# The end of a pair of token blocks in another order, with C21 and the gates' factors in PSUM

**Trace summary.** One profiled execution on the slowest core, in us unless ns is written; L12 is line 12 of the kernel. 1 busy time (PEld: TensorE's weight loads), 2 busy tenths in 40 slices (PEclk: granted clock), 3 DMA queues, 4 the chain that ended last, 5 costly groups with the idle time before them and its releaser, 6 DMA issues.

```text
span 2618.0 us, 38013 instructions
## 1 busy us (share of the span) xinstructions
PE 2554.0 (98%) x14418; PEld 2103.1 (80%) x14418; DVE 1559.1 (60%) x2293; ACT 994.5 (38%) x1722; POOL 1640.6 (63%) x1329
## 2 busy tenths in 40 slices
PE   7889999999999999999999999999999999999998
PEld 6678878788778888888888888888887888888887
DVE  3555544544667555555566666666666566666666
ACT  4653322322434334343343333333334433333333
POOL 2385400200477777777767777877779777777776
PEclk8999999999999999999999999999999999999999
DMA  9765544334266666666665554555554555555553
GB/s 208 161 223 221 211 151 161 148 145 149 104 257 230 255 252 230 235 257 251 249 242 208 204 226 177 217 193 188 214 189 187 211 209 205 197 201 209 187 223 117
DMA packets 190061, 530.42 MB, mean 203 GB/s; under 512 B 55544, under 2 KB 124088, under 8 KB 170680
## 3 DMA queue, kind: packets, MB, share of 16 engines
q1 hardware_dynamic: 168792, 517.43, 53.7%
q10 hardware_dynamic: 21088, 10.55, 1.6%
HBM read 367.41 MB, written 160.60 MB: 202 GB/s over the span
## 4 chain that ended last, share of the span: by engine, by line
PE 92%; DVE 3%; issue 2%; POOL 2%; ACT 2%; ACTq 0%; DVEq 0%; POOLq 0%
PE bank L1010 46%; PE bank L1109 22%; PE bank L1087 19%; PE bank L918 1%; PE bank L972 1%; PE bank L948 1%; DVE tmp L1734 1%; POOL H L871 1%; PE bank L960 1%; POOL X L749 0%; PE bank L982 0%; ACT X L1346 0%; DVE hid L1888 0%; DVE hid L1944 0%; PE bank L987 0%
## 5 line engine op out<-in xcount | busy, mean ns | idle before, releaser
L1010 PE MATMUL bank<-X,W 128*128 128x512 f32 x5550 | 1397.1, 390 | 11.7 <-DVE tmp L1731 4.2
L1010 PEld LDWEIGHTS bank<-X,W 128*128 128x128 f32 x5550 | 1038.5, 188 | 236.4 <-issue 17.3
L871 POOL TENSOR_TENSOR H<-tmp,H 128x512 fp32r<-128x512 f32 x448 | 579.6, 1307 | 285.5 <-ACT H L1550 284.3
L1109 PE MATMUL bank<-H,W2n 128*128 128x512 f32 x2688 | 682.3, 389 | 5.6 <-POOL H L871 2.4
L1789 DVE TENSOR_TENSOR Y<-Y,bank 128x512 f32<-128x512 f32 x752 | 496.9, 682 | 262.4 <-PE bank L1109 262.3
L1109 PEld LDWEIGHTS bank<-H,W2n 128*128 128x128 f32 x2688 | 504.1, 188 | 112.9 <-POOL H L871 6.3
L1550 ACT ACTIVATE H<-tmp 128x512 fp32r<-128x512 f32 x448 | 276.9, 630 | 464.9 <-DVE tmp L1819 238.8
L1087 PE MATMUL bank<-W,hid 128*128 128x512 f32 x1536 | 385.5, 390 | 2.6 <-DVE Y L1769 1.5
L1087 PEld LDWEIGHTS bank<-W,hid 128*128 128x128 f32 x1536 | 287.9, 188 | 64.2 <-issue 4.2
L749 POOL TENSOR_TENSOR X<-Y,X 128x1024 fp32r<-128x1024 f32 x30 | 79.8, 2667 | 368.5 <-ACT X L1346 368.5
L1766 DVE SCALAR_TENSOR_TENSOR Y<-bank,gate,Y 128x512 f32<-128x512 f32 x224 | 167.0, 747 | 165.8 <-PE bank L1087 164.7
(11 more groups left out here) (121 smaller groups left out, 2140.3 us busy)
## 6 DMA issues: line engine op xcount, KB each, us to landing
W<-w_kept SPq DMA_DIRECT2D x88, 1792.0 KB, 11.6
W2n<-w2n_kept SPq DMA_DIRECT2D x64, 1536.0 KB, 8.2
w_kept<-W SPq DMA_DIRECT2D x44, 1792.0 KB, 8.1
raw<-in_moe_w_dram SPq DMA_DIRECT2D x64, 512.0 KB, 4.3
w2n_kept<-W SPq DMA_DIRECT2D x32, 1024.0 KB, 7.9
w2n_kept<-tmp SPq DMA_DIRECT2D x64, 512.0 KB, 7.9
W2n<-w2n_kept SPq DMA_DIRECT2D x64, 256.0 KB, 3.2
W<-w_kept SPq DMA_DIRECT2D x12, 1024.0 KB, 9.1
```

Source lines behind the costliest of these rows:

```text
L871: nc.gpsimd.tensor_tensor(H[:, pos, 1], hidden_at(k, pos), H[:, pos, 0].bitcast(F32), ALU.subtract).then_inc(h_lo, 1)
L1010: last = nc.tensor.matmul(into[:, :], W1[:, c % 2, ws, w_slot, kc, :], X[:, pos, xs, kc, :], start=(start and kc == 0 and n == 0), stop=(k ...
L1109: last = nc.tensor.matmul(b_half[pair][half][:, :], W2n[k % 2][:, a, blk, half * P:(half + 1) * P], H[:, h, b, :], start=(q in (0, 5) and ...
```

**Old kernel.**

| what | value |
|---|---|
| time, median of 3 | 2624.56 us |
| the profiled execution's own time | 2619.76 us |
| its span in the trace | 2618.0 us |
| PE busy (TensorE matmul) | 2554.0 us, 98% |
| PEld (TensorE weight load) | 2103.1 us, 80% |
| DVE (VectorE) / ACT (ScalarE) / POOL (GpSimd) | 1559.1 / 994.5 / 1640.6 us |
| granted TensorE clock, mean | 0.995 of full speed |
| chain that ended last | PE 92%, DVE 3%, issue 2%, POOL 2%, ACT 2% |
| PE idle that ended with C21 (DVE L1731) | 4.2 us in 3 waits |
| PE idle that ended with the seed (ACT L1394) | 3.7 us in 3 waits |

**Reference program.**

```python
a = exp(scale * q @ k_full.T - max) ; a /= a.sum() + 1e-9      # local attention, chunks of 32, window of 56, 8 memory keys
x = attention output as [3072, 512]
x = ((x @ w_a) * (x @ w_b)) @ w_out                            # first block: 512 -> 1536 -> 512
logits = x @ w_gate ; logits -= logits.max() ; P = exp(logits) # second block: 8 experts, 512 -> 1024 -> 512
for _ in range(8):
    P /= P.sum(1, keepdims=True) + 1e-9
    P /= P.sum(0, keepdims=True) + 1e-9
    P *= N / E
out = sum over e of P[:, e:e+1] * (relu(x @ w1[e]) @ w2[e])
```

**Patch.** At the end of a pair in the first block, the second chain's C21 is written to a PSUM bank (bank 6) instead of `tmp[:, 4]`, and `times` reads it there; it is formed before two g_lo and an accumulate that stood before it (at v = 17 after the two g_lo, but before the accumulate). VectorE also makes the low part of x operand 5 in the old unit instead of the new one. ScalarE copies operand 4, seeds the next unit's bank, and copies operand 5 before its last g_hi; operand 6 (T4) is copied two or more steps later in the new unit. GpSimd makes x operand 1 of the second block before the last piece of that unit's W1 low part. In the gates' rounds, the row and column factors lie in PSUM (bank 6) instead of SBUF (`lg`).

```diff
...
         gate = sb("gate", [P, N // P, E], F32)
         ident = sb("ident", [P, P], F32)
-        row_s, col_s, col_t, one = lg[:, 0:N // P], lg[:, 32:32 + E], lg[:, 64:64 + E], lg[:, 96:97]
+        col_s, top, one = lg[:, 32:32 + E], lg[:, 64:65], lg[:, 96:97]
         w1_kept = nc.dram_tensor("w1_kept", [2 * V1 + V2, P, 4 * NP * P], F32).ap()
...
         b_down = bank[3:6]
         b_half = bank[3:5], bank[5:7]
         b_lg, b_gate = bank[6], bank[7]
         b_sum = bank[6]
+        row_s, col_t = b_sum[:, 256:256 + N // P], b_sum[:, 384:384 + E]
+        b_c21 = bank[6]
...
                 operand_lo(2, 2, i)
             up_sums(C1)
             operand_lo(3, 0, 0)
-            up_lo(C1)
-            for i in range(1, len(X_POOL)):
+            up_lo(C1, (0, 1, 2))
+            operand_lo(3, 0, 1)
+            up_lo(C1, (3,))
+            for i in range(2, len(X_POOL)):
                 operand_lo(3, 0, i)
             for u in range(V2 - 1):
                 up_sums(C1 + u + 1)
...
                 p, i = unit_of(v)
                 n, of = first_use(v + 1), (p + 1) % PAIRS
                 c = 2 * v
-                if c > 0:
+                if c > 0 and first_use(v) is None:
                     seed(c)
-                if v > 0:
-                    operands_late(v)
                 if fresh(v) and v > 0:
                     up_hi(c + 1)
-                if v > 0:
+                if v > 0 and first_use(v) is None:
                     act.wait_ge(f_g, 4 * v)
+                elif v > 0:
+                    act.wait_ge(c_21, c)
                 copy_u(c, tmp[:, 4])
                 act.wait_ge(p_prod, NP * c + 4)
                 if v > 0:
                     act.wait_ge(f_lo, 4 * v - 3)
                 nc.scalar.activation(tmp[:, 0], bank[BANK_A][:, :], ACT.Copy).then_inc(f_a, 1)
+                if v > 0:
+                    operands_late(v, (6,))
                 copy_v(c, tmp[:, 5])
                 if fresh(v):
                     down_hi(v)
...
                 g_hi(v, 2, 0, 1)
                 if n is not None:
                     operand_hi(n, of, 2, c)
+                    operand_hi(n, of, 4, c)
+                    seed(c + 1)
+                    operand_hi(n, of, 5, c)
                 g_hi(v, 3, 1, 0)
-                if n is not None:
-                    operand_hi(n, of, 4, c)
             def block_sums_hi(u):
...
                 p, i = unit_of(w)
                 n = first_use(w + 1)
                 u_at, v_at = U_1, V_1
-                seed(c)
-                operands_late(w)
+                if u > 0:
+                    seed(c)
                 if n is not None:
                     operand_hi(n, p + 1, 0, c)
                 if u + 1 < V2:
...
                 down_hi(w)
                 act.wait_ge(p_prod, NP * c + 4)
                 first_h_hi(u, 0, bank[BANK_A][:, :], 0, 0)
+                operands_late(w, (6,))
                 copy_v(c, v_at)
                 if u == 0:
                     up_hi(c + 1, (2, 3))
...
             def times(v, n, b):
                 nc.vector.tensor_tensor(tmp[:, n], tmp[:, n], b, ALU.mult).then_inc(f_g, 1)
+            def last_of_pair(v, n, of, b):
+                operand_sum(n, of, 2)
+                if v + 1 < M1:
+                    sum_21(b, b_c21[:, :], tmp[:, 4])
+                g_lo(v, 1, 1, 1)
+                g_lo(v, 2, 0, 1)
+                if v + 1 == M1:
+                    sum_21(b, b_c21[:, :], tmp[:, 4])
+                    accumulate(v - 1, 7)
+                dve.wait_ge(c_21, b + 1)
+                times(v, 3, b_c21[:, :])
+                operand_lo(n, of, 3)
+                if v + 1 < M1:
+                    accumulate(v - 1, 7)
+                operand_sum(n, of, 4)
+                operand_lo(n, of, 5)
+                g_lo(v, 3, 1, 0)
             def accumulate(w, g):
...
             def shift_logits():
                 dve.wait_ge(g_total, 1)
-                link(nc.vector.tensor_reduce(col_t[:, 0:1], b_sum[:, 0:P], AX.X, ALU.max))
-                nc.vector.tensor_scalar(gate[:, :, :], gate[:, :, :], col_t[:, 0:1], None,
+                link(nc.vector.tensor_reduce(top, b_sum[:, 0:P], AX.X, ALU.max))
+                nc.vector.tensor_scalar(gate[:, :, :], gate[:, :, :], top, None,
                                         ALU.subtract).then_inc(g_shift, 1)
             def sinkhorn_round(i):
...
                 a, b = 2 * v, 2 * v + 1
                 accumulate(v - 1, 0)
                 accumulate(v - 1, 1)
-                if v > 0 and first_use(v) is not None:
-                    operand_lo(first_use(v), p, 5)
                 if v > 0:
                     dve.wait_ge(f_lo, 4 * v - 2)
                 sum_22(a, tmp[:, 1], tmp[:, 5])
...
                 dve.wait_ge(f_a, 2 * v + 2)
                 dve.wait_ge(p_prod, NP * b + 6)
                 times(v, 2, bank[BANK_B][:, :])
+                if n is not None:
+                    last_of_pair(v, n, of, b)
+                    continue
                 g_lo(v, 1, 1, 1)
-                if n is not None:
-                    operand_sum(n, of, 2)
                 accumulate(v - 1, 7)
                 g_lo(v, 2, 0, 1)
                 sum_21(b, tmp[:, 4], tmp[:, 4])
...
                 times(v, 3, tmp[:, 4])
                 if v > V1 and v % V1 == 1:
                     copy_logits(2 * (v // V1) - 1)
-                if n is not None:
-                    operand_lo(n, of, 3)
                 g_lo(v, 3, 1, 0)
-                if n is not None:
-                    operand_sum(n, of, 4)
             def first_h_lo(u, n, of, f, l):
                 dve.wait_ge(e_hi, 4 * u + n + 1)
...
                 slots = [3 * (u - 2) + g for g in range(3)] if u in (2, 3, 4) else [SINKHORN + 1] * 3
                 accumulate(w - 1, 0)
                 accumulate(w - 1, 1)
-                if first_use(w) is not None:
-                    operand_lo(first_use(w), p, 5)
                 if u == 1:
                     copy_logits(T - 2)
                 accumulate(w - 1, 2)
```

**Outcome.** Change in run time: -0.25%.

| | before | changed |
|---|---|---|
| time, median of 8 runs | 2622.39 us | 2615.03 us |
| lowest to highest | 2617.85 to 2624.56 | 2610.65 to 2619.92 |
| the profiled execution's own time | 2619.76 us | 2610.65 us |
| span in the trace | 2618.0 us | 2608.9 us |

The ratio is 0.9975, 95% interval 0.9966 to 0.9984: 6.6 us less (0.0025 x 2622.39), with 4.2 to 8.9 in the interval. The change makes the kernel faster. The medians themselves differ by 7.4 us. The median before was 2624.56 us with three runs and is 2622.39 with eight.

A forecast was written before the change was run, and what follows sets the result against it. TensorE, busy 2554.0 of 2618.0 us, was taken as the bound. Gains of 5.8, 2.0, 1.55 and about 0.7 us were summed to 10.0; 2624.56 - 10 gave about 2614.5 us, with 2609.5 to 2620 holding it 8 times in 10.

The forecast's parts named there:

- The two first ends: First block's first two pair ends: TensorE's waits for C21 (1.47 us) and the seed (1.45 us) both go, 5.8 us.
- thin margin: Third low part, x operand 2 and last weight piece come about when TensorE asks for them; 1 us allowed back.
- its new place ahead of the late high part: ScalarE's order at pair ends: the seed goes ahead of the high part awaiting C21's fourth product, removing a 1.45 us wait.
- this price: VectorE's multiply at a pair's end: 2.33 us with both inputs in SBUF, its sister 0.67 us with one in PSUM.
- The third end: Second block's start, with waits of 1.22 us before the first down product and 0.78 us for the seed: 2.0 us gained.
- The gates' rounds: Scaling with its factor in PSUM near 0.6 us each time; removes a 1.55 us wait and about 0.7 us of smaller ones.
- The strongest way to no gain: Sums moved ahead delay down-bank adds and GpSimd's operands 2 to 6; TensorE stops elsewhere, time near 2623 us; within 0.2%: 0.16.
- The sum, 10 us: Whole kernel: gains at the three ends and in the gates' rounds total 10.0 us, taken from 2624.56 us.

**Why the prediction was right, and where it was not.**

The main cause of the gain: at the ends of the first two pairs of token blocks TensorE no longer stands twice for 1.5 us, for the sum C21 and for the seed (ScalarE's copy of bank A into bank B). That gave 2.9 and 2.8 us; the first end took 11.64 us before and 8.78 after. And in the gates' rounds GpSimd no longer holds VectorE (3.1 us). The third end gave 2.0 us of it back. That makes 2.9 + 2.8 + 3.1 - 2.0 = 6.8 us by the traces; the ratio of 0.9975 makes 6.6.

**The two first ends, "2 x 2.92 = 5.8 us": right**, 5.7 us. The two waits and their restarts were worth more, but a new one of 0.3 us came at each end, for GpSimd's low part of x operand 2, which the prediction had named as a thin margin. The wait for C21 went because VectorE forms the sum earlier, as said: with the sum put back behind the add and the low parts, still in PSUM, it was 1.5 us again.

For the seed the prediction gave one reason, its new place ahead of the late high part. That would have been enough: with the new order but C21 in SBUF, where the fourth multiply took 2.89 us, the seed still came in time. But it was not needed: with the seed put back there was no wait for it, and with both sum and seed put back and only C21's place in PSUM kept there was none either. With both inputs in SBUF GpSimd holds the multiply (2.33 us in the kernel before), with one in PSUM it takes 0.68. The prediction had this price, but from a row in which GpSimd was idle; that it holds beside a busy GpSimd only the changed kernel showed.

What the prediction did not say is how the two parts depend on each other. Between the same two products around an end, the kernel before takes 22.5 us; with C21 moved to PSUM in the old order 20.8; with the new order and C21 in SBUF 23.8; with both 19.7. With the order alone TensorE waited 2.2 us for a later operand at each of the two ends and then ran at half clock for a while (granted clock 0.51 at the second end, six products in 2.93 us instead of 1.52). The order pays only together with the PSUM bank.

**The third end, "operand 1 comes earlier and the low parts stand ahead of the accumulate: 2.0 us": this step failed**, by 4.0 us: it cost 2.0. The prediction read what the change did to the two waits that stood there (1.22 us before the first down product, 0.78 us for the seed) and not what it put behind. Of the first 0.65 us stayed, the second went. ScalarE now copied T4 (the seventh x operand) after a later product, GpSimd sat idle 5.91 us for it, and then its low parts of the next weights came late: 1.50 and 0.67 us of wait. With T4's copy alone put back to the top of the unit both went, and from first to last gate product it took 2.7 us less. The first add of a down product to Y stood behind the sum for T4, which took 3.23 us beside GpSimd (1.21 in the kernel before): 0.74 us of wait. With the add ahead as well that wait went, 0.4 us for W2's low part came, and that stretch was 0.4 us shorter still; that kernel took 2611.04 us, ratio 0.9957. With C22, the sum that an earlier multiply of the same unit reads, in PSUM too at this end, the 0.65 us fell to 0.2 and that stretch lost another 0.6 us (2610.62 us, ratio 0.9951). The three moves gave back 3.7 of the 4.0 us. The prediction allowed 1 us for thin margins and named the last weight piece among them, but the piece that came late belongs to the next chain of products.

**The gates' rounds, "1.55 us" and "about 0.7 us of smaller ones": right**, a little small: the wait of 1.55 went, 1.4 us of smaller ones became 0.5, and the stretch from the last gate product on is 3.1 us shorter. With this part alone the kernel took 2617.93 us, ratio 0.9983; without it, 2619.16 us, ratio 0.9986, and both waits were back. The prediction called the operation the row scaling; it is the column scaling.

**The strongest way to no gain**, that the sums moved ahead would delay adds and GpSimd's operands so that TensorE stops elsewhere, happened in part and at the third end only: the 0.74 us for the add is of this kind. The larger waits there, 1.50 and 0.67 us, came from ScalarE's later copy of T4, which that rival does not name.

**The sum, 10 us**, is above the 6.6 measured, by the third end. The forecast time of 2614.5 us still lies 0.5 us from the measured 2615.03, because the median before it was counted from, 2624.56, was 2.2 us above the 2622.39 of eight runs. The two errors offset each other, and that is luck: the closeness of the time does not show that the sum was right.

**What to carry to other kernels.**

Where GpSimd and VectorE both work from SBUF, a VectorE operation on the way to TensorE should read one input from PSUM, or start before GpSimd does: the fourth multiply's 0.68 us became 2.3 to 2.9 us otherwise. Where a bank is free this was cheap here: forming C21 in the bank took 0.69 us against 0.68 in SBUF. An order that brings work earlier can need it: the new order without the bank made each end 1.2 us longer. An order of engines that works by 0.1 us is broken by making one of them faster: taking 1 us from a multiply cost TensorE 3.6 us of wait at each of two ends. And after a move, look not at the wait that was aimed at but at the first thing each engine does next: GpSimd's 5.91 us of idle time showed where the third end lost.

**What the runs showed of the hardware.**

- A VectorE operation of 24 elements in each partition, from and to SBUF with one tensor input, took 2.10 us when a GpSimd operation had started 0.33 us before it, and 0.19 us in the median of eight; the two ended 0.04 us apart. With both operands in PSUM it took 0.19 us beside GpSimd.
- Two VectorE operations and two of GpSimd, all in SBUF and one behind the other on each engine, took turns: VectorE's took 2.74 and 2.82 us instead of 0.68.
- TensorE's clock did not fall with waits of 1.5 us: the granted clock stayed at 1.00 through the two 1.47 and 1.45 us waits of the kernel before. After an idle time of 2.21 us it was 0.51, and after 3.57 us 0.50, the lower of its levels, 1.2 GHz; the six products behind took 2.93 and 2.90 us instead of 1.52. The same wait did not always cost the same: at the first end, after 2.20 us, the first six took 2.31 us and the next six 2.49. The Trainium skill, page "TensorE: Matmul & The Clock Gate", section "What's actually happening", has the two levels and that idle time brings the lower one. Both traces agree. So the waits of 2.21 and 3.57 us each cost about 1.4 us more, at the six products behind them, than their own length.
